# Attention's steps at other places among the products, and splits and joins of 16-bit halves as single operations

## The edit

The sites of attention's steps and of the router's dot products are other ones. Each pair of ScalarE operations, one for the low and one for the high halves, becomes one operation over both, with twice the elements; it raises its semaphore by 2.

```diff
--- before.py
+++ after.py
@@ -52,11 +52,11 @@
     return [(site, step, j) for j, of_tile in enumerate(sites) for step, site in zip(ATTENTION_STEPS, of_tile)]
 
 
-ATTENTION = attention_at((3, 5, 7, 7, 10, 11, 11, 13, 17, 18), (7, 8, 12, 11, 16, 17, 18, 19, 23, 24),
-                         (13, 14, 18, 17, 22, 23, 24, 25, 28, 30))
-
-
-DOTS = (4, 5, 5, 6, 8, 9, 10, 10, 12, 13, 14, 14, 15, 16, 16, 18, 19, 20, 20, 21, 22, 22, 24, 25, 26, 26, 27)
+ATTENTION = attention_at((2, 5, 7, 6, 9, 11, 12, 13, 17, 18), (8, 10, 13, 12, 16, 18, 18, 20, 23, 24),
+                         (13, 15, 19, 17, 22, 24, 24, 25, 27, 28))
+
+
+DOTS = (4, 5, 5, 6, 7, 7, 8, 10, 10, 11, 13, 15, 16, 17, 19, 19, 20, 21, 21, 22, 22, 23, 25, 25, 26, 26, 27)
 DOTS_LAST = (4, 4, 5, 5, 6, 6, 7, 7, 8, 8, 9, 9, 10, 10, 11, 11, 12, 12, 13, 13, 14, 14, 15, 15, 16, 16, 17)
 ROUTER = [(b, "dot", n) for n, b in enumerate(DOTS)] + [
     (28, "route", 0), (29, "rexp", 0), (30, "gate", 0), (31, "ranks", 0), (31, "place", 0)]
@@ -1226,28 +1226,23 @@
                     wait(act, halves_turned, 16 * dma_tile(B, j))
                     both = probs[:, par_of(half, j), :, :, :].rearrange("p h a k -> p (h a k)").bitcast(U16).rearrange(
                         "p (n t) -> p n t", t=2)
-                    for t in range(2):
-                        act.activation(halves[:, t, :], both[:, :, t], ACT.Copy).then_inc(halves_done, 1)
+                    act.activation(halves[:, :, :].rearrange("p t n -> p n t"), both, ACT.Copy).then_inc(halves_done, 2)
                 elif step == "join":
                     act.wait_ge(halves_turned, 16 * (dma_tile(B, j) + 1))
                     both = probsT[:, :, :].rearrange("p h q -> p (h q)").bitcast(U16).rearrange("p (n t) -> p n t", t=2)
-                    for t in range(2):
-                        act.activation(both[:, :, t], halvesT[:, t, :], ACT.Copy).then_inc(joined, 1)
+                    act.activation(both, halvesT[:, :, :].rearrange("p t n -> p n t"), ACT.Copy).then_inc(joined, 2)
                 elif step == "x_halves":
                     act.wait_ge(v_free, T + 1)
                     wait(act, x_halves_turned, 16 * dma_tile(B, j))
                     both = flat(x_sb).bitcast(U16).rearrange("p (n t) -> p n t", t=2)
-                    for t in range(2):
-                        act.activation(x_halves[:, t, :], both[:, :, t], ACT.Copy).then_inc(x_halves_done, 1)
+                    act.activation(x_halves[:, :, :].rearrange("p t n -> p n t"), both, ACT.Copy).then_inc(x_halves_done, 2)
                 elif step == "x_join":
                     D3 = dma_tile(B, j)
                     act.wait_ge(x_halves_turned, 16 * (D3 + 1))
                     wait(act, h_full, FT * B)
                     raw = xT_raw[:, 1 - half, :, j * P:(j + 1) * P]
                     both = raw.bitcast(U16).rearrange("p c (n t) -> p c n t", t=2)
-                    for t in range(2):
-                        act.activation(both[:, :, :, t], x_halvesT[:, t, :].rearrange("p (c n) -> p c n", n=P),
-                                       ACT.Copy).then_inc(x_joined, 1)
+                    act.activation(both, x_halvesT[:, :, :].rearrange("p t (c n) -> p c n t", n=P), ACT.Copy).then_inc(x_joined, 2)
                     act.wait_ge(x_joined, 2 * D3 + 2)
                     act.activation(xT_hi[:, 1 - half, :, j * P:(j + 1) * P], raw, ACT.Copy).then_inc(xhi_done, 1)
                 elif step == "x":
```

## The computation

```python
def _attn_ref(q, k, v, mem_k, mem_v):          # q, k, v: 4 x 8 x 768 x 64
    chunk, left_ctx, right_ctx = (32, 16, 8)   # 8 memory keys
    ...
    for c in range(nc):
        ...
        scores = scale * np.matmul(q_c, k_full.transpose(0, 1, 3, 2))
        scores = scores - np.max(scores, axis=-1, keepdims=True)
        a = np.exp(scores)
        a = a / (np.sum(a, axis=-1, keepdims=True) + 1e-09)
        out[:, :, c_start:c_end] = np.matmul(a, v_full)

def _moe_ref(x, w_in, w_out):                  # 3072 tokens, 512 -> 2048 -> 512
    h = x @ w_in
    g = h * np.cos(h)
    return (g @ w_out).astype(np.float32)

def _moe2_ref(x, w_skip, w_gate, w1, w2):      # 8 experts, 512 -> 1024 -> 512
    do_compute = x @ w_skip > 0
    out = x.copy()
    xc = x[do_compute]
    logits = xc @ w_gate
    e_idx = np.argmax(logits, axis=1)
    ...
    for e in range(E):
        mask = e_idx == e
        h = np.maximum(xc[mask] @ w1[e], 0.0)
        y[mask] = gate_w[mask, None] * (h @ w2[e])
    out[do_compute] = xc + y
```

## Baseline

| | |
|---|---|
| time, median of 3 runs | 819.19 us (816.85 to 819.8) |
| profiled execution, its own time | 818.75 us |
| its span | 817.1 us |
| TensorE busy | 786.2 us, 96% |
| VectorE busy | 609.7 us, 75% |
| ScalarE busy | 540.7 us, 66% |
| granted TensorE clock, mean | 0.998 of full |

### Profiler output for the unedited kernel

How to read it: one execution, slowest core, us unless ns; L and a number is a source line. 1 busy time by engine, 2 the same in 40 slices (tenths; PEclk the granted TensorE clock), 3 DMA queues, 4 the chain that set the end, 5 groups by cost and what they waited for, 6 DMA issues and landing times. The chain is left out here.

```text
span 817.1 us, 18159 instructions
## 1 busy us (share of the span) xinstructions
PE 786.2 (96%) x7218; PEld 694.1 (85%) x7218; DVE 609.7 (75%) x1378; ACT 540.7 (66%) x950; POOL 78.2 (10%) x96
## 2 busy tenths in 40 slices
PE   7999998999999999999999999999999999999997
PEld 4888887888888888888888888888988889999996
DVE  4688778868877887678678867877965887855563
ACT  3788587768877787687687678875465655553441
POOL 1100000010002000100100010002021422221000
PEclk9999999999999999999999999999999999999999
DMA  7932554415413631642064317303206698556300
GB/s 270 393 113 66 153 169 117 66 20 177 116 40 76 138 99 41 127 133 79 14 168 118 66 5 191 78 15 101 80 1 247 199 399 293 201 185 250 123 15 29
DMA packets 81022, 105.59 MB, mean 129 GB/s; under 512 B 47519, under 2 KB 47519, under 8 KB 80800
## 3 DMA queue, kind: packets, MB, share of 16 engines
q1 hardware_dynamic: 77440, 98.03, 39.5%
q0 software_dynamic: 3488, 6.30, 2.3%
HBM read 80.52 MB, written 17.00 MB: 119 GB/s over the span
## 5 line engine op out<-in xcount | busy, mean ns | idle before, releaser
L979 PE MATMUL h_ps<-xT_hi,in_hi 128*128 128x384 f32 x512 | 177.5, 347 | 1.8 <-DVE xT_lo L1475 1.8
L979 PE MATMUL h_ps<-xT_hi,in_lo 128*128 128x384 f32 x512 | 172.3, 337 | 0.0
L979 PE MATMUL h_ps<-xT_lo,in_hi 128*128 128x384 f32 x512 | 171.8, 336 | 0.0
L993 PE MATMUL y_ps<-out_hi,g_lo 128*128 128x512 f32 x384 | 151.6, 395 | 0.0
L993 PE MATMUL y_ps<-out_lo,g_hi 128*128 128x512 f32 x384 | 151.4, 394 | 0.0
L993 PE MATMUL y_ps<-out_hi,g_hi 128*128 128x512 f32 x384 | 150.2, 391 | 0.3 <-DVE g_lo L1591 0.3
L1274 ACT ACTIVATE us<-h_ps 128x384 f32<-128x384 f32 x128 | 62.5, 488 | 115.1 <-PE h_ps L979 114.6
L1499 DVE CUSTOM_DVE_ANT_0 products<-x,w_rep 128x512 bf16<-128x512 f32 x189 | 129.8, 687 | 2.7
L979 PEld LDWEIGHTS h_ps<-xT_hi,in_hi 128*128 128x128 f32 x512 | 96.1, 188 | 9.5 <-DVE xT_lo L1475 2.3
L1591 DVE TENSOR_TENSOR g_lo<-hs,g_hi 128x384 fp32r<-128x384 f32 x128 | 70.9, 554 | 39.0 <-ACT g_hi L1284 39.0
L979 PEld LDWEIGHTS h_ps<-xT_lo,in_hi 128*128 128x128 f32 x512 | 96.2, 188 | 3.2
(11 more groups left out here) (215 smaller groups left out, 1403.1 us busy)
## 6 DMA issues: line engine op xcount, KB each, us to landing
raw_b<-w SPq DMA_DIRECT2D x32, 512.0 KB, 7.0
raw_a<-w SPq DMA_DIRECT2D x32, 512.0 KB, 6.6
k_sb<-qk SPq DMA_DIRECT2D x22, 512.0 KB, 4.4
v_sb<-v SPq DMA_DIRECT2D x22, 512.0 KB, 3.9
x_mid<-x SPq DMA_DIRECT2D x24, 256.0 KB, 5.8
out<-x SPq DMA_DIRECT2D x24, 256.0 KB, 6.3
q_sb<-qk SPq DMA_DIRECT2D x22, 256.0 KB, 3.5
in_raw<-w_in SPq DMA_DIRECT2D x4, 1024.0 KB, 7.7
```

Of the source, the lines that this page charges most:

```text
L979: last = pe.matmul(h_ps[:, f % 2, 0:BN], w[:, dc, f * P:(f + 1) * P], x[:, half, dc, :], start=(n == 0), stop=(n == 3 * DC - 1))
L993: last = pe.matmul(y_ps[:, j, :], g[:, f % RING, j * P:(j + 1) * P], w[:, f, :], start=(f == 0 and n == 0), stop=(f == FT - 1 and n == 2))
```

## Measured

Slower: a run takes 11.9% more time than it did.

The changed kernel takes 916.06 us, the kernel before 818.5 us: a ratio of 1.119, 95% interval 1.117 to 1.122. It is 97.6 us slower, against a forecast of 807 us.

What follows compares the result with a forecast made beforehand. TensorE, busy 96% of the span, was taken to set the time. From 819.2 us, 14.1 us of waiting for the join came off, giving 805.1; 1.9 us for crowded steps made 807 us, range 803.5 to 813.

Steps and rivals of the forecast that it cites:

- The split's duration: On ScalarE, one split over 1024 elements was to take about 1.05 us instead of 1.25 for its two operations.
- ScalarE off the path: ScalarE, busy 66% of the span, matters only where TensorE stands for it; shortening its work is worth almost nothing.
- The forecast saving of 25 us: Splits and joins as single operations were to save some 25 us of ScalarE's time over 72 pairs.
- the wait of the values product for the join: In attention, TensorE's values product waits 18 times for ScalarE's join; two sites between them were to remove all 14.1 us.
- crowded steps: In the six blocks, exp of tile 2 moves behind the cosine, leaving g_hi and g_lo little room: 0.3 us each, +1.9 us.
- The other side: In the blocks, late g_lo and a split jumping between planes end at about 822 us; held unlikely, slower given 0.03.
- the 15.4 us: g_lo late by one table load, 1.28 us, in two steps of each of the six blocks: +15.4 us.

## Looking back

### Why the prediction was wrong

**The main cause.** The split of a 32-bit tile into two planes of 16-bit halves takes 4.89 us as the change writes it, where its two operations took 1.14 us together, because consecutive writes land in different planes. With nothing changed but the order of the same operation (all of one plane, then all of the other) it takes 1.04 us and the kernel 799.86 us in place of 916.06. Copies measured alone, both with consecutive reads, took 4.71 us when they wrote into two planes in turn and 1.06 us when they wrote straight on, so it is the writes and not the reads.

**The split's duration.** The prediction said that a single split "should take about 1.05 us", from a conversion of 1024 elements that writes them next to each other. This is the step that failed: the term for the split came out at 4.89 us, and the sum of 807 us held no cost for it at all. The row had the right number of elements and the wrong pattern. A row with a warning stood in the same profile: the pairwise join, which writes every second half, took 776 ns for 512 elements where the split, which writes consecutive halves, took 625. The prediction used that difference for the join, where the change did away with such writes, and not for the split, where the change brought in writes still further apart. Copies measured by themselves give the size: 0.83 ns for an element next to the last one, 1.13 ns at every 4 bytes, 4.4 ns when it leaves its 16 bytes.

**ScalarE off the path.** The prediction held that ScalarE's time "is worth almost nothing", since it was busy 66% of the span and TensorE 96%. That was true for savings: joins as single operations save 8 us of ScalarE's time and the kernel stays at 799.9 us against 800.2. (The forecast saving of 25 us was too high already in its own figures: it took a pair to last the sum of two means, 1.25 and 1.55 us, where neighbouring operations overlap and the pairs took 1.14 and 1.40. With split and join as single operations and the split in the order of the planes all four kinds took 79.9 us in place of 91.7.) It was not true for costs. With one of the two kinds of split long the kernel took 858.1 or 856.9 us, with both 916.1, with none 799.9: each of the 36 costs 3.2 us of the 3.75 us by which it is longer. TensorE's waits for g_lo went from 0.3 to 83 us. Every step of a block needs a g that goes through four operations of ScalarE and as many of VectorE; that most of each delay arrived at TensorE shows that within a step there is little slack, whatever the mean over the span says.

**The sites.** The prediction took 14.1 us off for the wait of the values product for the join, and that was right: moving that product by one site alone gave 803.6 us against 818.4. It then added 1.9 us for crowded steps, which did not come. All new sites together, with the old operations, gave 800.2 us, and in its trace the waits for the low part of a block's input, which VectorE makes last (1.8 us), and for a load of keys (1.4 us) are gone too; that these two make up the rest is read off the waits and was not tested by itself. The new places of the dot products are part of this: without them the same attention sites took 809.5 us.

**The other side.** The prediction named a long split among the ways to end slower, for 822 us at 3 in 100, together with late g_lo. The mechanism was named rightly (a split whose writes jump between the planes), but its size was missing: the 15.4 us are g_lo late by a table load of 1.28 us in 12 steps, the split's own length got no term, and the long splits alone cost 116. The prediction ruled it out by the 0.3 us that g_lo had cost so far, which says how late g_lo was and not how close it stood to being late.

**The clock.** TensorE's products took 30 us longer in all, at a mean granted clock of 0.956, and the clock fell to the level of 1.2 GHz behind the longest waits. That is a consequence and not a second cause of the loss: with 60.2 us of extra products filling the longest waits the clock was 0.996, the kernel's own products took 19 of the 30 us less, and the kernel still took 913.9 us. What the other 11 us of longer products are was not settled.

### What to carry to other kernels

Cost an operation by a row that writes in the same pattern, not by one of the same size: keep the innermost dimension of the output next to each other, and where 16-bit halves must be taken from or put into two planes, let the read be the side that jumps. When two operations are merged, write out the new order of the writes first. And before an operation on an engine "off the path" is made longer, look at how closely the bottleneck's inputs arrive in the steps it stands in; a small wait so far is no measure of the slack.

### What the runs showed of the hardware that was not expected

- A ScalarE copy writes a lone 16-bit element at 4.4 ns, a lone 32-bit one at 1.75 ns and neighbours at 0.83 ns. Lone means that each lands in another 16 bytes than the last; how far away makes little difference: 4.2 to 4.5 ns for a half word from 16 B to 4 KB. Aligned pairs of halves cost no more than a word (1.09 us for 1024 elements); the same pairs shifted by 2 bytes cost 3.15 us.
- The price depends on the side: the single join reads two planes in turn and writes consecutively, and takes 1.18 us for 1024 elements; the single split does the opposite and takes 4.89. Scattered reads are not free either: 256 half words read every 16 B took 652 ns, 1.75 ns each above the 204 ns.
- VectorE shows the same with other numbers: two planes in turn 2.74 us for 1024 elements of 16 bits, one plane after the other 0.69 us.
- The long split took 4.89 us among the kernel's work and 4.71 us with all other engines idle. What the remaining 0.18 us are was not settled.
